# Second-batch attention moved into the feed-forward steps of an attention, GELU and routed-experts kernel

**Profile.** One profiled execution on the slowest core, in us unless ns is written; L12 is line 12 of the kernel. 1 busy time (PEld: TensorE's weight loads), 2 busy tenths in 40 slices (PEclk: granted clock), 3 DMA queues, 4 the chain that ended last, 5 costly groups with the idle time before them and its releaser, 6 DMA issues.

```text
span 608.9 us, 10091 instructions
## 1 busy us (share of the span) xinstructions
PE 566.8 (93%) x3106; PEld 461.5 (76%) x3107; DVE 326.6 (54%) x516; ACT 258.9 (43%) x408; POOL 153.2 (25%) x206
## 2 busy tenths in 40 slices
PE   4989988999999999999999999679899999999893
PEld 3557776788888888888888888567788888888672
DVE  6777786544545435454535656772827322158721
ACT  3446555544444444434534346422636122246420
POOL 3488886000000000000000001501725312136611
PEclk9999998999999999999999999869999999999898
DMA  7965757500000100000100330105934501117100
GB/s 196 239 142 141 177 138 226 225 1 0 0 0 1 69 1 1 0 0 1 69 1 0 136 142 17 70 18 220 333 121 163 187 34 52 34 58 262 65 17 24
DMA packets 62702, 54.55 MB, mean 90 GB/s; under 512 B 33679, under 2 KB 49039, under 8 KB 62672
## 3 DMA queue, kind: packets, MB, share of 16 engines
q1 hardware_dynamic: 60112, 46.56, 25.4%
q0 software_dynamic: 2560, 7.61, 3.5%
HBM read 47.86 MB, written 7.08 MB: 90 GB/s over the span
## 4 chain that ended last, share of the span: by engine, by line
PE 79%; POOL 7%; issue 5%; DVE 3%; DMA 2%; ACT 2%; SPq 0%; POOLq 0%; DVEq 0%; ACTq 0%
PE ps L1091 69%; PE ps L1085 5%; POOL pn L448 3%; PE ps L1200 2%; POOL sc L442 2%; POOL kcat L432 1%; DMA kst<-in_k_dram 1%; DVE onehot L870 1%; DVE w1s L1036 1%; PE ps L1112 1%; DMA qst<-in_q_dram 1%; PE ps L1137 1%; ACT w1s L712 1%; DVE hT_lo L934 1%; POOL kcat L431 0%
## 5 line engine op out<-in xcount | busy, mean ns | idle before, releaser
L484 POOL COPY gix<-gather_ix 128x1 int32 (+1 forms) x17 | 11.2, 660 | 290.1 <-DVE gather_ix L916 260.1
L1091 PE MATMUL ps<-w1s,xs_hi 128*128 (+1 forms) x240 | 79.5, 414 | 3.4 <-DVE xs_lo L929 3.4
L1091 PE MATMUL ps<-xhi,wi_hi 128*128 128x512 f32 x192 | 76.5, 399 | 0.2 <-DVE wi_lo L784 0.2
L1091 PE MATMUL ps<-wo_hi,g_hi 128*128 128x512 f32 x192 | 75.7, 394 | 0.4 <-DVE g_lo L840 0.4
L1091 PE MATMUL ps<-xhi,wi_lo 128*128 128x512 f32 x192 | 75.1, 391 | 0.0
L1091 PE MATMUL ps<-xlo,wi_hi 128*128 128x512 f32 x192 | 75.0, 391 | 0.0
L1091 PE MATMUL ps<-wo_hi,g_lo 128*128 128x512 f32 x192 | 74.8, 390 | 0.0
L1091 PE MATMUL ps<-wo_lo,g_hi 128*128 128x512 f32 x192 | 74.7, 389 | 0.0
L838 DVE TENSOR_TENSOR gf<-ps,sig 128x512 f32<-128x512 f32 x48 | 33.2, 691 | 60.8 <-ACT sig L631 60.8
L631 ACT ACTIVATE sig<-ps 128x512 f32<-128x512 f32 x48 | 28.7, 599 | 75.1 <-PE ps L1091 75.1
L1091 PEld LDWEIGHTS ps<-w1s,xs_hi 128*128 128x128 f32 x240 | 46.3, 198 | 13.0 <-issue 3.9
(11 more groups left out here) (191 smaller groups left out, 1052.5 us busy)
## 6 DMA issues: line engine op xcount, KB each, us to landing
over_xhi<-in_moe_w_dram SPq DMA_DIRECT2D x10, 1024.0 KB, 4.9
over_xlo<-in_moe_w_dram SPq DMA_DIRECT2D x20, 512.0 KB, 4.6
vwin<-in_v_dram SPq DMA_DIRECT2D x20, 192.0 KB, 3.0
kst<-in_k_dram SPq DMA_DIRECT2D x6, 512.0 KB, 4.9
qst<-in_q_dram SPq DMA_DIRECT2D x48, 64.0 KB, 3.0
vst<-in_v_dram SPq DMA_DIRECT2D x6, 512.0 KB, 5.1
x_rows<-x SPq DMA_DIRECT2D x12, 256.0 KB, 2.4
wi<-in_moe_w_in_dram SPq DMA_DIRECT2D x1, 2560.0 KB, 11.1
```

What stands on the lines that cost most here:

```text
L1091: last = pe.matmul(dst, lhs[x], rhs[y], start=start and i == 0, stop=stop and i == 2)
```

**Old kernel.**

| what | value |
|---|---|
| median time | 610.36 us |
| profiled execution | 610.64 us, span 608.9 us |
| TensorE busy | 566.8 us (93%) |
| VectorE, ScalarE, GpSimd busy | 326.6, 258.9, 153.2 us |
| sigmoid, one (`sig`) | 599 ns |
| product, one (`gf`) | 691 ns |
| cast of the activation, one (`g_hi`) | 621 ns |
| cast of an output weight, one (`wo_hi`) | 622 ns |
| rest of the activation, one (`g_lo`) | 692 ns |
| in 33 to 110 us: `sc` subtraction and `pn` product on GpSimd, one | 988 and 1009 ns |
| in 33 to 110 us: `sc`, `mx` on VectorE, one | 656 and 643 ns |
| in 33 to 110 us: exponential on ScalarE, one | 603 ns |
| mean matmul of one value tile (two records in the chain) | about 0.97 us |

**Computes.**

```python
# q, k, v: (2 batches, 8 heads, 768, 64)
k_sum = k.reshape(B, H, nb, 32, D).max(axis=3)       # 24 blocks of 32 keys
v_sum = v.reshape(B, H, nb, 32, D).mean(axis=3)
scores = concat([where(|i - j| < 16, q k^T / 8, -1e9), q k_sum^T / 8 + log(32)])
x = softmax(scores) @ concat([v, v_sum])             # -> (1536 tokens, 512)
h = x @ w_in                                         # 512 -> 2048
x = (h * sigmoid(1.702 * h)) @ w_out                 # 2048 -> 512
# then each token goes to the expert of its largest gate logit (8 experts):
out[mask] = gate_w * (relu(x[mask] @ w1[e]) @ w2[e])
```

**Change tried.** Only the 12 groups of batch 0 run ahead of the feed-forward, and of these only eight contexts. The rest of the attention is put into steps 0 to 31: scores and a context in even steps, turned weights and a query in odd ones, the three key tiles of batch 1 in steps 0 to 2, the value means of batch 1 in step 5. Exponentials and sigmoids then alternate on ScalarE. GpSimd adds two value rows before the mean, so that one matmul serves where two did. `kst` and `vst` hold three tiles instead of two. The weights of a step are loaded into rings of four steps, once for each chunk, so three times in all. The loops over steps are written out. The gate logits of the first chunk are formed in steps 17 to 22.

The diff, cut to its added core:

```diff
+    AHEAD = 4
+    FAST = GB
+    DEEP = 2 * TPC
...
+        kst = sba("kst", [P, ST // 2, H, 2 * D])
+        vst = sba("vst", [P, ST // 2, H, 2 * D])
...
+        wi = sba("wi", [P, AHEAD, KD, P])
+        wo = sba("wo", [P, AHEAD, DM])
...
+        def tick(n):
+            return FAST + n // 2
+
+        def context_group(n):
+            g = tick(n) - 4
+            return g if n % 2 == 0 and n < 2 * NF and DEEP <= g < G else None
+
+        def score_group(n):
+            g = tick(n) - 2
+            return g if n % 2 == 0 and n < 2 * NF and FAST <= g < G else None
+
+        def turn_group(n):
+            g = tick(n) - 3
+            return g if n % 2 == 1 and n < 2 * NF and DEEP < g < G else None
+
+        def query_group(n):
+            g = tick(n) - 1
+            return g if n % 2 == 1 and n < 2 * NF and FAST <= g < G else None
+
+        LATE_KEYS = {0: (3, 0), 1: (4, 0), 2: (5, 0)}
+        SUMS_SLOT = 5
+        TURN_SLOTS = {NF + 1 + i: i for i in range(TPC)}
+        LOGIT_SLOT = NF + 6
...
+            def load_weights(n):
+                f = n % NF
+                if n >= AHEAD:
+                    sp.wait_ge(wil_ok, n - AHEAD + 1)
+                sp.dma_start(wi[:, n % AHEAD, :, :], wi_src[:, :, f * P:(f + 1) * P]).then_inc(w_landed[n % AHEAD], 16)
+                if n >= AHEAD:
+                    sp.wait_ge(wol_ok, n - AHEAD + 1)
+                sp.dma_start(wo[:, n % AHEAD, :], wo_src[:, f, :]).then_inc(w_landed[n % AHEAD], 16)
...
+                    load_weights(n + AHEAD)
+                if context_group(n) is not None and context_group(n) + RING < G:
+                    load_window(context_group(n) + RING)
+                if query_group(n) is not None and query_group(n) + RING < G:
+                    load_q(query_group(n) + RING)
+                if n in (NF + 1, 2 * NF + 1):
+                    store_rows(n // NF - 1)
...
+            def add_rows(n):
+
+                buf = n % (ST // 2)
+                pool.wait_ge(v_in[buf], 16 * (n // (ST // 2) + 1))
+                pool.tensor_tensor(vst[:, buf, :, 0:D], vst[:, buf, :, 0:D], vst[:, buf, :, D:2 * D],
+                                   ALU.add).then_inc(va_ok, 1)
...
+            for i in range(FAST):
+                subtract_max(i)
+                if i >= 1:
+                    normalise(i - 1)
+                if i + 2 < FAST:
+                    keys_of(i + 2)
+                if i < ST // 2:
+                    add_rows(i)
+            normalise(FAST - 1)
+            for n in range(2 * NF):
+                if score_group(n - 1) is not None:
+                    subtract_max(score_group(n - 1))
+                if query_group(n) is not None:
+                    keys_of(query_group(n))
+                if score_group(n - 1) is not None:
+                    normalise(score_group(n - 1))
+                if n in (1, 2, 3):
+                    add_rows(ST // 2 + n - 1)
...
+            def step(n):
+                u, (c, f) = n % 2, divmod(n, NF)
+                if n < STEPS:
+                    if n + 1 < STEPS:
+                        split_in(n + 1)
+                    if n == SUMS_SLOT + 1:
+                        act.wait_ge(vs_ps, ST)
+                        act.copy(vsum[LOC:KEYS, :], ps[0:NSUM, 7, :]).then_inc(vs_sb, 1)
+                    if n - 1 in TURN_SLOTS:
+                        gate_copy(TURN_SLOTS[n - 1], 7)
+                    if score_group(n - 1) is not None:
+                        exponent(score_group(n - 1))
+                    act.wait_ge(h_ps, n + 1)
                     after(act, gf_ok, n - 1)
                     act.activation(sig[:, u, :], ps[:, u, :], ACT.Sigmoid, scale=1.702).then_inc(sig_ok, 1)
+                if c == NC_ - 1 and 1 <= f <= TPC:
                     gate_copy((c - 1) * TPC + f - 1)
+                if n < STEPS:
+                    act.wait_ge(gf_ok, n + 1)
                     after(act, o_done, n - 1)
                     act.copy(g_hi[:, u, :], gf[:, u, :]).then_inc(gh_ok, 1)
+                if context_group(n) is not None:
+                    context_high(context_group(n), 7)
+                if turn_group(n) is not None:
+                    turned_weights(turn_group(n), 7)
+                if query_group(n) is not None:
+                    query(query_group(n), 6)
+                if n in LATE_KEYS:
+                    late_keys(LATE_KEYS[n][0], 0)
+                    late_keys(LATE_KEYS[n][0], 1)
+                if n == SUMS_SLOT + 2:
+                    act.wait_ge(o_ps, FAST)
+                    act.wait_ge(vs_sb, 1)
+                    for m in range(RING):
+                        act.copy(vwin[LOC:KEYS, m, :], vsum[LOC:KEYS, :]).then_inc(sums_ok, 1)
...
+            def step(n):
+                u, (c, f) = n % 2, divmod(n, NF)
+                if n < STEPS:
+                    if n + 1 < STEPS:
+                        split_in(n + 1)
+                    if score_group(n - 1) is not None:
+                        total(score_group(n - 1))
+                        guarded(score_group(n - 1))
+                        inverse(score_group(n - 1))
+                    if n == LOGIT_SLOT + 1:
+                        dve.wait_ge(lg_ps, TPC)
+                        dve.tensor_copy(logits[:, 0:TPC, :], ps[:, 6, CH - TPC * E:CH].rearrange("p (i e) -> p i e", e=E)
+                                        ).then_inc(lg_sb, 1)
+                    dve.wait_ge(sig_ok, n + 1)
                     after(dve, gh_ok, n - 1)
                     dve.tensor_tensor(gf[:, u, :], ps[:, u, :], sig[:, u, :], ALU.mult).then_inc(gf_ok, 1)
+                    dve.wait_ge(gh_ok, n + 1)
                     dve.tensor_tensor(g_lo[:, u, :], gf[:, u, :], g_hi[:, u, :].bitcast(F32),
                                       ALU.subtract).then_inc(gl_ok, 1)
+                if score_group(n) is not None:
+                    score(score_group(n), 6)
+                if context_group(n) is not None:
+                    context_low(context_group(n), 7)
+                if score_group(n) is not None:
+                    maximum(score_group(n))
...
+                i = n % (ST // 2)
+                pe.wait_ge(va_ok, n + 1)
+                pe.matmul(ps[0:NSUM, 7, :], blk_mean[:, i, :], vst[:, i, :, 0:D], start=i == 0,
+                          stop=i == ST // 2 - 1).then_inc(vs_ps, 1)
...
+            for n in range(ST // 2):
+                keys(n)
+            pe.wait_ge(q_pads, 1)
+            query(0, 0)
+            query(1, 0)
+            for i in range(FAST):
+                if i == 1:
+                    pe.wait_ge(kt_sb, ST)
+                    pe.wait_ge(ktv_sb, ST)
+                scores(i, 1 + i % 2)
+                if i >= 3:
+                    after(pe, pt_ok, i - 4)
+                    turn_weights(i - 3, 3 + (i - 3) % 2)
+                if i >= 4:
+                    after(pe, xlo_ok, i - 5)
+                    context(i - 4, 5 + (i - 4) % 2)
+                if i + 2 < FAST:
+                    query(i + 2, 0)
+                if i < ST // 2:
+                    values(i)
...
+            def beside(n):
+
+
+                if n - 1 in TURN_SLOTS:
+                    pe.wait_ge(gt_ok, TURN_SLOTS[n - 1] + 1)
+                if context_group(n) is not None:
+                    g = context_group(n)
+                    pe.wait_ge(pt_ok, g + 1)
+                    if n == SUMS_SLOT + 1:
+                        pe.wait_ge(vs_sb, 1)
+                    context(g, 7)
+                if score_group(n) is not None:
+                    scores(score_group(n), 6)
+                if turn_group(n) is not None:
+                    g = turn_group(n)
+                    pe.wait_ge(xlo_ok, g)
+                    turn_weights(g, 7)
+                if query_group(n) is not None:
+                    g = query_group(n)
+                    if g == FAST:
+                        pe.wait_ge(kt_sb, 3 * ST)
+                        pe.wait_ge(ktv_sb, 3 * ST)
+                    else:
+                        pe.wait_ge(s_sb, g)
+                    if n == LOGIT_SLOT + 1:
+                        pe.wait_ge(lg_sb, 1)
+                    query(g, 6)
+                if n in LATE_KEYS:
+                    late_keys(LATE_KEYS[n][0], 0)
+
+            def behind(n):
+
+                if n in LATE_KEYS:
+                    late_keys(LATE_KEYS[n][0], 1)
+                if n == SUMS_SLOT:
+                    pe.wait_ge(pt_ok, turn_group(n) + 1)
+                    for i in range(ST // 2, ST):
+                        values(i)
+                if n in TURN_SLOTS:
+                    if context_group(n) is not None:
+                        pe.wait_ge(xlo_ok, context_group(n) + 1)
+                    else:
+                        pe.wait_ge(pt_ok, turn_group(n) + 1)
+                    gate_turn(TURN_SLOTS[n], 7)
+                if n == LOGIT_SLOT:
+                    pe.wait_ge(wg_landed, 16)
```

(323 more changed lines are left out.)

288 lines of the change are left out of this document (69 added, 219 removed).

**Effect.** The edit cost 4.1% of the run time.

The changed kernel took 634.8 us (median; 634.12 to 636.44) against 610.44: a ratio of 1.0408, 95% interval 1.0376 to 1.0439. It is 24.4 us slower, 32.8 us above the forecast of 602.

The account below looks back on a forecast made before the run. It took the attention groups, about 3 us each on GpSimd, to bound the kernel up to the first feed-forward step, then a full TensorE. Terms -49 - 4 + 40 + 3 = -10 us gave 602 us, between 591 and 616.

Parts of the forecast that it names:

- The first hidden layer at 54 us: Front ahead of the feed-forward: the first hidden layer starts at 54 us instead of 103.15, 49 us gone.
- Ninth normalisation at 53.81 us before, three key tiles and first queries 5 us earlier: Front: batch 0's ninth normalisation read at 53.81 us; key tiles and first queries no longer queue behind a two-slot ring, 5 us.
- TensorE gets 40 us back inside the steps; stalls of 3: Feed-forward steps: moved scores, turned weights, queries, contexts 35 us, about 40 with key tiles and means; first steps may stall 3.
- 278.3 - 4 + 40 + 3 = 317 us: First hidden layer to feed-forward end: 4 us off for two last groups and GELU bubble, 40 moved work, 3 stalls.
- The round through ScalarE stretches to 14.8 us: Steps: table loads and hops stretch 13.1 us; TensorE waits 1.5 us in 13 pairs, 20 lost, 620 us; slower overall 0.32.
- Streaming the weights three times off the path: Feed-forward steps: loading the weights three times is off the path; no time was put on it.

**Why the prediction was wrong.**

The prediction was 10 us faster, 591 to 616; the kernel became 24.4 us slower. The main cause is the order of instructions in the queues of the shortened front, the 12 groups ahead of the feed-forward: with the additions of value rows moved ahead of GpSimd's loop, and the rounding of the last context ahead of the feed-forward and the rests of the first weights put in another order at the end of the front, and no work taken away, the kernel (the mended kernel, below) took 611.79 us instead of 634.8. The two orders cost 23.0 of the 32.8 us by which the forecast was missed, the additions' place alone 16.1.

- **"The first hidden layer at 54 us": this step failed.** It began at 76.94. I had priced the front by the pace of the groups before, about 3 us on GpSimd, and by how much work each engine has. The change had put a link between two queues that did not exist before: the mean matmul on TensorE waits for an addition on GpSimd, which stands behind that group's softmax, and the next group's scores stand behind the matmul. Little overlapped from group to group: three rounds of 8.7 to 9.65 us. TensorE waited 13.4 us for three additions of 1.26 us. With the additions alone moved ahead of the loop the pace was 2.95 us, the layer began at 60.54, and the kernel took 618.67 us.
- **The end of the front was left out of the sum.** The eighth context was done at 70.9 us, but ScalarE took it up at 75.98, behind an exponential that waited for GpSimd. The cast of a weight on ScalarE, awaited by VectorE ahead of its next scores, spread the last groups to some 4.6 us. With ScalarE taking that rounding ahead of the last exponential, and VectorE the weight rests one group later, and the additions left where they were, the last groups came 3.0 and 3.3 us apart, the layer began at 73.0 and the kernel took 628.24 us. In the kernel before, the same casts came behind the last exponential.
- **The half clock was a consequence.** The granted clock was 0.50 from 20 to 40 us, the 1.2 GHz level, where TensorE was busy for 9.5 of the 20 us, and it stretched the scores from 1.08 to 2.01 us, which made each round longer. In the mended kernel TensorE was busy for 16.06 us of that window and the clock was 1.00 from 20 to 100 us. That agrees with the Trainium skill, "TensorE: Matmul & The Clock Gate", Part 1, by which the array's clock follows how busy it has been.
- **"Ninth normalisation at 53.81 us before, three key tiles and first queries 5 us earlier": two errors that cancel.** The row at 53.81 is the eighth normalisation; the ninth is at 56.76. In the mended kernel the ninth came at 48.63, 8.1 us earlier and not 5, and the first hidden layer at 54.8. So that the mended kernel meets the forecast's 54 is luck in part: a row read 3 us too early and a gain put 3 us too low. Only 2 us of the 8.1 were there at the first scores, which began at 15.7 us instead of 17.72; how the rest divides among the moved key tiles, means and copies was not tried.
- **"TensorE gets 40 us back inside the steps; stalls of 3": the prices were right, the stalls too low.** Scores, turned weights and contexts measured their forecast (1.08, 0.44, 0.61 us each). From the first hidden layer to the end of the feed-forward the forecast was 278.3 - 4 + 40 + 3 = 317 us; in the mended kernel it took 326.7. Of the 9.4 us too many, 3.6 are waits above the 3 allowed for (3.9 for the late key tiles, 2.1 and 0.6 for copies behind table loads), and about 2.6 are a hidden layer that took 5.32 us at half clock behind the gate logits. About 1 is the key tiles and means, some 6 us (3.2 and 2.75) where 5 were allowed. Some 2 us are not attributed.
- **"The round through ScalarE stretches to 14.8 us", the way to slower that I named, did not happen.** It was to be the chain through sigmoid, scores and exponential and back, with two table loads for each pair of steps. The pair took 13.52 us with TensorE full (13.3 forecast, as a step of 24 matmuls, put at 5.33 us, takes 5.48), beside 25 table loads of 1.28 us in the steps. Taking 24 of them out of the mended kernel, with a sigmoid in the place of the second batch's exponential and thus another function computed, moved the end of the feed-forward by 3.2 us only. The kernel came out slower for a reason that the forecast did not hold.
- **Streaming the weights three times off the path: right.** No wait of TensorE in the steps is for a weight's transfer or a weight's rest.

The gain of 10 us is not there in the mended kernel either: 611.79 against 610.1 in the same comparison, as the steps took 9.4 us more than the sum allowed. What the row additions, which halve the mean matmuls, are worth alone was not tried.

**What to carry to other kernels.**

When a change makes engine A wait for engine B inside a software pipeline, write down the queue orders of both and follow them once round: if A's wait stands ahead of the work that feeds B's next round, the round's whole latency is paid each time, however little either engine has to do. Its mark in this profile was two engines waiting for each other through a third, while none was busy for long. Work that depends on nothing in the loop belongs ahead of it, and in a queue the operation on which the next stage waits belongs ahead of one that waits itself.

**What the runs showed of the hardware that was not expected.**

- **The clock fell behind a block of narrow matmuls, though TensorE counted as busy.** The gate logits of four tiles are 32 matmuls of 8 columns in one block. In the mended kernel (the value additions ahead of GpSimd's loop and the end of the front reordered), the window ahead of them, theirs, and that of the hidden layer behind them (PE, PEld, DVE, ACT and POOL busy, then granted clock, DMA share, GB/s):

```profile
216.00:221.20 5.20, 5.20 (x43) 4.25 (x41) 3.71 (x7) 1.55 (x4) 0.18 (x1) 1.00 0.49 136
221.20:225.00 3.80, 3.80 (x33) 3.80 (x32) 2.25 (x3) 3.72 (x5) 2.41 (x3) 0.87 0.24 72
225.00:230.40 5.40, 5.40 (x14) 4.13 (x15) 0.42 (x3) 0.59 (x1) 0.98 (x1) 0.50 0.16 46
```

  TensorE is busy throughout, yet the clock is at its lower level behind the block, and 12 matmuls took 5.32 us instead of 2.75; so the busy share in a profile does not tell by itself which clock is granted. In the changed kernel the 12 matmuls behind the same block took 4.46 us at a mean clock of 0.61. With eight logits matmuls to a step, later in the changed kernel's feed-forward, the 12 that follow keep the pace (2.88 us).

- **A change of activation table cost the load alone.** In the mended kernel an exponential ended at 180.23 us, the load ran from 180.25 for 1.28 us, and the sigmoid began at 181.54. The Trainium skill, "ScalarE: Activation LUTs", "What ACT_TABLE_LOAD costs", gives 1283 ns for the load, with which the trace agrees, and some 1380 ns of draining on top, which no such pair here shows.
